# Linear attention with two dense layers: the opening's key-value products by 32 stationary columns, fill products in a TensorE wait, and one weight rounding placed later

**Profile.** How to read it: one execution, slowest core, us unless ns; L and a number is a source line. 1 busy time by engine, 2 the same in 40 slices (tenths; PEclk the granted TensorE clock), 3 DMA queues, 4 the chain that set the end, 5 groups by cost and what they waited for, 6 DMA issues and landing times.

```text
span 868.2 us, 18395 instructions
## 1 busy us (share of the span) xinstructions
PE 861.0 (99%) x7516; PEld 710.6 (82%) x7516; DVE 598.0 (69%) x859; ACT 473.4 (55%) x896; POOL 501.8 (58%) x377
## 2 busy tenths in 40 slices
PE   8999999999999999999999999999999999999998
PEld 6888888888888888888888888888888888888886
DVE  8775557665755674653466787787787787787775
ACT  7856233233313333321344867777776777777775
POOL 8768444645444543332357677666666566566564
PEclk9999999999999999999999999999999999999999
DMA  7641113211201130302122000100100100100001
GB/s 275 249 156 62 60 61 116 66 60 61 98 23 60 62 119 3 120 2 109 37 74 73 0 1 2 37 1 0 38 1 0 37 2 1 37 0 2 37 1 37
DMA packets 12324, 47.25 MB, mean 54 GB/s; under 512 B 1488, under 2 KB 2384, under 8 KB 12240
## 3 DMA queue, kind: packets, MB, share of 16 engines
q1 hardware_dynamic: 12096, 45.95, 15.4%
q10 hardware_dynamic: 144, 0.13, 0.0%
HBM read 41.36 MB, written 4.72 MB: 53 GB/s over the span
## 4 chain that ended last, share of the span: by engine, by line
PE 97%; DVE 1%; DMA 1%; issue 0%; ACT 0%; SPq 0%; DVEq 0%
PE acc L694 15%; PE acc L696 15%; PE acc L695 15%; PE hid_y L694 11%; PE hid_y L695 11%; PE hid_y L696 11%; PE sc L696 4%; PE sc L695 4%; PE sc L694 4%; PE hid_y L822 3%; PE sc L806 2%; DMA x2T<-in_win 1%; PE sc L843 1%; DVE area L1043 0%; ACT area L505 0%
## 5 line engine op out<-in xcount | busy, mean ns | idle before, releaser
L416 POOL TENSOR_TENSOR g_l<-g_f,g_h 128x512 fp32r<-128x512 f32 x96 | 140.5, 1464 | 213.9 <-ACT g_h L533 209.2
L694 PE MATMUL acc<-g_h,wout_h 128*128 128x512 f32 x564 | 222.1, 394 | 0.0
L696 PE MATMUL acc<-g_h,wout_l 128*128 128x512 f32 x564 | 219.7, 390 | 0.0
L695 PE MATMUL acc<-g_l,wout_h 128*128 128x512 f32 x564 | 219.5, 389 | 0.0
L427 POOL TENSOR_TENSOR area<-area 128x512 f32<-128x512 f32 x96 | 126.2, 1315 | 102.6 <-ACT area L551 102.6
L694 PE MATMUL hid_y<-x_h,win_h 128*128 128x512 f32 (+1 forms) x435 | 168.9, 388 | 0.0
L695 PE MATMUL hid_y<-x_l,win_h 128*128 128x512 f32 (+1 forms) x435 | 168.6, 388 | 0.0
L696 PE MATMUL hid_y<-x_h,win_l 128*128 128x512 f32 (+1 forms) x435 | 168.6, 387 | 0.0
L533 ACT ACTIVATE g_h<-g_f 128x512 fp32r<-128x512 f32 x96 | 60.3, 628 | 157.3 <-DVE g_f L1088 156.5
L432 POOL TENSOR_TENSOR g_l<-g_f,g_h 128x512 fp32r<-128x512 f32 x95 | 126.6, 1333 | 31.6 <-ACT g_h L566 31.6
L1157 DVE TENSOR_SCALAR area<-area 128x512 f32<-128x512 f32 x96 | 87.2, 908 | 55.6 <-POOL area L427 55.6
(11 more groups left out here) (156 smaller groups left out, 1199.9 us busy)
## 6 DMA issues: line engine op xcount, KB each, us to landing
x2T<-in_nat SPq DMA_DIRECT2D x10, 736.0 KB, 4.1
area<-in_nat SPq DMA_DIRECT2D x10, 736.0 KB, 4.2
x2T<-in_tt SPq DMA_DIRECT2D x10, 512.0 KB, 3.9
area<-in_tt SPq DMA_DIRECT2D x10, 512.0 KB, 4.0
out<-x2T SPq DMA_DIRECT2D x17, 256.0 KB, 2.2
x2T<-in_win SPq DMA_DIRECT2D x4, 768.0 KB, 8.2
x2T<-in_wout SPq DMA_DIRECT2D x4, 768.0 KB, 7.8
area<-in_win SPq DMA_DIRECT2D x4, 768.0 KB, 4.3
```

The source lines that it names most:

```text
L416: pool.tensor_tensor(g_l[:, m % 4, :], g_f[:, m % 2, :], g_h[:, m % 4, :].bitcast(F32), ALU.subtract).then_inc(s_gl1, 1)
L694: pe.matmul(dst, wh, xh, start=first, stop=False)
L695: pe.matmul(dst, wh, xl, start=False, stop=False)
L696: return pe.matmul(dst, wl, xh, start=False, stop=last)
```

**Timings so far.**

| what | value |
|---|---|
| time, median of 3 | 869.74 us (869.72 to 870.49) |
| profiled execution | 870.22 us, span 868.2 us |
| TensorE busy | 861.0 us, 99% of the span |
| VectorE, ScalarE, GpSimd busy | 598.0, 473.4, 501.8 us |
| granted TensorE clock | 1.0 of full; full in each stretch that was looked at from 1 to 120 us |
| chain that ended last | TensorE 97% |

**Computes.**

```
def attention(r, k, v, w, u):          # batch 4, 8 heads, 768 steps, head_dim 48
    state = zeros((B, H, D, D)); y = zeros_like(r)
    for t in range(S):
        kt, vt, rt = k[:, :, t], v[:, :, t], r[:, :, t]
        cur = einsum('bhd,bhe->bhde', u[None] * kt, vt)
        y[:, :, t] = einsum('bhd,bhde->bhe', rt, state + cur)
        state = w[None, :, :, None] * state + einsum('bhd,bhe->bhde', kt, vt)
    return y
x = attention(...).transpose(0, 2, 1, 3).reshape(3072, 384)
h = x @ w_in                           # 384 -> 2048
x = (maximum(h, 0) ** 2) @ w_out       # 2048 -> 384
h = x @ w_in2
return (h - tanh(h)) @ w_out2
```

**Patch.** The opening's special form of the key-value product (two groups of 64 stationary columns for each pair of heads) is removed, and the first four tiles use the general form, four groups of 32. Behind the last transposition, and ahead of tile 0's output products, TensorE gets 32 products of 32 stationary and 16 moving columns that write a bank which later products overwrite; the wait on the decay table moves there from behind the scores. ScalarE's rounding of weight unit 4 moves from step 0 to step 1, where the program puts it behind tile 5's diagonal.

```
-        HI1_AT = {0: 4, 2: 5, 3: 6, 6: 7}
+        HI1_AT = {1: 4, 2: 5, 3: 6, 6: 7}
...
                 pe.wait_ge(s_scm, masks(T) if T < TPB else masks(T) + 2)
                 pe.wait_ge(s_kd, kv_count(T))
-                if T < TPB:
-                    for a in range(PAIRS):
-                        for g in range(2):
-                            mm = pe.matmul(kv_ps(T)[HP * g:HP * g + HP, D * a:D * a + D],
-                                           k_of(T)[:, P * a + HP * g:P * a + HP * g + HP],
-                                           v_of(T)[:, a, HP * g:HP * g + D], start=True, stop=True)
-                    mm.then_inc(s_kv, 1)
-                    return
                 for a in range(PAIRS):
                     for quad in range(4):
...
             transposed(3)
+            pe.wait_ge(s_tab, 1)
+            for n in range(32):
+                cols = slice(32 * (n % 4), 32 * (n % 4) + 32)
+                pe.matmul(acc2[cols, 0:16], ident[:, cols], ident[:, 0:16], start=True, stop=True)
             attend_first(0)
             score(2)
             score(3)
-            pe.wait_ge(s_tab, 1)
             attend_first(1)
```

**Estimate beforehand.** TensorE, busy in 99% of the span, was taken to bound the kernel. Savings of 0.35 + 0.17 us, about 0.5 us of 869.7, gave 869.2 us, range 868.6 to 869.9.

**Outcome.** New time over old: 1.0017, so close to no change.

| | before | after |
|---|---|---|
| time, median of 19 runs each | 870.15 us (869.48 to 870.83) | 871.56 us (870.12 to 872.54) |
| ratio, 95% interval | | 1.0017 (1.0010 to 1.0023) |
| profiled execution | 870.22 us | 871.33 us |
| span | 868.2 us | 869.4 us |
| instructions | 18395 | 18651 |

The change makes the kernel 1.4 us slower. TensorE's busy time did not grow; its waits did. This is the list of TensorE's waits from 0 to 120 us in the kernel after (us in total, times, longest); it answers to the earlier trace rows.

The account below looks back on a forecast made before the run.

Parts of the forecast that it names:

- Step 1: Opening's four key-value groups: 32 stationary columns take 0.55 us instead of 0.67, saving 0.3 to 0.4 us in all.
- Step 2: Fill products in the opening: about 1.1 us in a 0.8 us wait; the overrun is swallowed by the next wait, zero.
- Step 3: ScalarE's rounding behind tile 5's diagonal: the mask comes sooner, ending tile 4's key-value product's 0.2 us wait; 0.17 us summed.
- The strongest way to the slower side: Fill products in the opening take twice the reckoned pace, starting tile 0's chain and dense stream 1 us later: about 870.3 us.
- No clock to win back: Whole kernel: the granted clock is at full in all slices, so the change can gain nothing from it.

**Why the prediction was wrong.**

**The main cause.** TensorE's instructions are brought to it in blocks of 256, one packet of the DMA queue q8 each. The change adds 128 matmul records, with their weight loads 256 instructions, to the opening, just where TensorE issues short products one after another and the DMA engines are full of tile and weight data (DMA share 1.03 from 12 to 14 us). TensorE comes to the end of its loaded instructions at 15.3 us, and the next block is not usable until 17.56 us: it pauses 2.25 us in the middle of a group with all inputs at hand, and 0.50 us more one block later. About 1 us of this replaces a wait for a mask that was there before. At 22.59 us the opening is 1.67 us behind the old one; 1.2 us of that is left in the profiled span and 1.4 us in the time (871.56 beside 870.15 us, ratio 1.0017, interval 1.0010 to 1.0023), where 0.5 us less than before had been forecast.

**What shows it.** The 32 fill products alone bring the pause at the same record, 2.18 us, and one long product of 0.86 us in the fill's place, 2 records in place of 64, brings none and leaves the kernel at 869.96 us beside 870.01. With a 768 KB weight load of the changed kernel taken out of the block's way, the block's transfer begins at 13.27 us in place of 15.00, and the changed opening runs without either pause; that it also began 1.2 us late, behind a wait for data, helped the block to be in time. It is then 0.46 us shorter than the old one over the same stretch (8.13 beside 8.59 us) where with the pauses it is 1.63 us longer (10.22 us). The pauses are what stood against the gain. In that run the late weights cost more than this gave, 873.92 us, so no run here has the change without pauses and without a new wait; that the end would follow the opening is argued, not shown.

**Step 1, the key-value groups by 32 columns save 0.1 us each, 0.35 us in all.** Right in its direction, too small in its size, and priced in time alone. A group takes 0.55 us in place of 0.67, as read, but the output products ahead of it also move on sooner, 0.87 us from start to start in place of 1.01. From the start of tile 2's output products to the first dense product the old opening took 21.52 - 18.29 = 3.23 us, and the changed one, run without pauses, 22.21 - 19.59 = 2.62 us: 0.6 us for the first two groups. For the last two, 0.2 us was saved (0.85 us in place of 1.06). But a group also doubled its records, 16 to 32, and the four groups' 64 records are half a block of instructions. With these 64 records alone the kernel took 889.9 us.

**Step 2, the 32 fill products overrun the wait they stand in and the next wait swallows that: zero.** This step failed. It priced the fill in TensorE's time and put the loading of its instructions at nothing, without a reason. The size was even smaller than reckoned: the fill takes 0.74 us, not 1.1, and tile 0's output products start at 13.75 us in place of 13.68. But 64 records in 0.74 us use up in a moment what TensorE had loaded. They bring the end of the block from tile 1's output products, at about 17.7 us when it is moved back by 64 records, to 15.3 us. The block that came in time before (its packet began at 14.35 us) is now late, and the two pauses of 2.25 and 0.50 us stand where the sum had zero. The prediction's view of waits could show only engines that wait for each other. Instructions that arrive just in time leave no line there.

**Step 3, the diagonal ahead of the rounding ends a wait of 0.2 us.** It did: tile 4's key-value product at 44.13 us waits for nothing. With late openings and the rounding in its old place it waited 0.65 us (the fill alone), 0.73 us (the 32-column groups alone) and 1.91 us (the fill put in twice), so there the move looks worth more than forecast. But tile 5's product then waited 0.30 us for a mask of the tile behind it, where before it had not, so nothing of the 0.17 us was kept. The moved rounding, at 43.65 us, now stands ahead of a copy on ScalarE (line 511) that begins at 45.03 us where it began at 42.98. The chain behind that copy on ScalarE and VectorE, up to the masks of that tile, runs 1.6 us behind the old kernel's (58.84 beside 57.23 us), while TensorE at the scores just ahead is only 1.3 us behind (57.09 beside 55.79). The moved rounding was not run alone. It is not what made the kernel slower: at 30.55 us, before the rounding had its turn in either kernel, the products behind the opening's last key-value group were already 1.5 us late (29.04 us before), more than the 1.2 us at the end of the span.

**The strongest way to the slower side** was named as a fill that holds TensorE too long, 870.3 us. Its mechanism was wrong: the fill was quick, 0.74 us.

**"No clock to win back"** was true of the kernel before. It left out that there was clock to lose. In 11 of the 19 runs of the change the mean granted clock was 1.0, with a median of 871.13 us; in the other 8 it was 0.997 to 0.999, with a median of 872.27 us. So at full clock the change costs 1.0 us (871.13 beside 870.15), and the rest of the 1.4 us comes with the runs at a lower mean clock. The profiled execution is one of the 11, so the trace shows the pauses alone; what lowered the clock in the other 8 was not traced.

**Why the two halves belong together.** The fill alone cost 19.4 us and the 32-column groups alone 19.9 us, far more than the whole change. Each adds 64 records, half a block, and so shifts where the ends of blocks fall in everything that follows. A later tile's scores, output and key-value products are 64 + 96 + 32 = 192 records of some 15 ns, about 2.8 us; a block is about 127 records. In the kernel before, from 40 to 290 us, at most one packet starts inside a tile, in its last third (58.09 us in the tile from 55.79 to 58.54), and TensorE nowhere waits for it. With the fill alone packets start earlier in most tiles, and TensorE comes to the end of what is loaded before the tile is over or right behind it: at 61.13 us in the tile that began at 59.40, where TensorE then stood still until 63.41. Such pauses take up to 1.9 us each in the two kernels. Dense products between the tiles are mostly 54 records of 227 ns, 12 us, in which a block has time to arrive. A tile and such a stretch are 246 records, nearly two blocks, so a bad phase stays bad over many tiles. A second set of 32 fill products behind the opening's third dense product, 64 records more, brought the phase back and the time from 889.4 to 872.8 us.

The Trainium skill, in "Runtime: NRT & Kernel Launch", section "Instruction fetch mechanics", says that a sequencer refills its instruction memory in 16 KiB blocks of 256 instructions over a DMA queue of its own while it executes. The count of packets here agrees (60 packets, 0.98 MB, for 15288 matmuls and weight loads). It calls the cost of a block's end "mostly hidden"; that holds for the old opening, and not for the changed one with its 2.25 us, nor for the kernels with half a block more and their 19 us.

**What to carry to other kernels.**

Count instructions as well as engine time wherever TensorE issues short products: here 128 records of about 15 ns pass in 2 us, and a block needed 2.2 us or more from the start of its transfer until TensorE went on, besides its wait behind data. A change in the number of short products shifts the block ends of everything behind it, so one that looks bad or good may owe it to the phase: compare it with one that adds the same number of instructions. And a wait on "issue" (one that no engine ended) in the middle of a group is the sign to look for, beside the instruction queue's packets in the DMA view.

**What the runs showed of the hardware that was not expected.**

- From the start of a packet of the instruction queue q8 to TensorE going on took 2.6 us (15.00 to 17.56) and 2.8 us (18.71 to 21.50) in the changed kernel, 2.4 us (20.09 to 22.46) with the weight load placed somewhat later, and 2.2 to 2.8 us in the later pauses of the kernel with the fill alone. The packet's start moved with the data in flight: 13.27 us with 768 KB less ahead of it, 15.00 us in the changed kernel. It was 14.35 us before the change.
- A pause of some 2.2 us can cost the clock too. With the fill products put in twice, TensorE paused from about 15.3 to 17.45 us; the stretches of 2 us show the granted clock fall to 0.50, that is 1.2 GHz, and come back (us, busy us, records, PEclk, DMA share, GB/s):

```profile
14.00:16.00 2.00, 1.27 (x43) 1.00 0.54 214
16.00:18.00 2.00, 0.55 (x16) 0.76 0.01 3
18.00:20.00 2.00, 2.00 (x49) 0.50 0.30 41
20.00:22.00 2.00, 2.00 (x66) 0.88 0.76 244
22.00:24.00 2.00, 2.00 (x66) 1.00 0.91 264
```

- The same pause in the profiled execution of the change left the clock at 1.00 in all stretches. So a pause of this length costs the clock in some executions and not in others. Behind the longer ones, 2.60 us with the weight load somewhat later and 3.33 us with it behind two tile loads, the clock was 0.50 as well (24 to 26 us and 30 to 34 us).
